# Order of two groups of transfers at the start of an attention and two-MLP kernel

### What does this kernel compute?

```python
q_assign = argmax(einsum('bhsd,hcd->bhsc', q_n, c_n), -1)      # B=2 H=8 S=768 D=64, 16 clusters
k_assign = argmax(einsum('bhsd,hcd->bhsc', k_n, c_n), -1)      # q_n, k_n, c_n: normalized
mask = q_assign[:, :, :, None] == k_assign[:, :, None, :]
scores = where(mask, q @ k.T / sqrt(D), -1e9)
x = softmax(scores) @ v                                        # heads side by side: 1536 x 512
h = x @ moe_w_in;   x = softplus(h) @ moe_w_out                # 512 -> 2048 -> 512
h = x @ moe2_w_in;  out = rational(h) @ moe2_w_out             # cubic over quadratic
```

### What was edited?

The transfer of the first head's q mask rows, with its wait for the masks, is put ahead of the loads of the next pair's raw q and k (384 KB each) in SyncE's order. Nothing else differs.

```diff
             load_raw(0)
             place(0, 0)
+            place_masks(0, 0)
             next_raw(0)
-            place_masks(0, 0)
             stage_piece(0, w1[0])
             place(1, 0)
             place_masks(1, 0)
```

### What did one profiled run look like?

One profiled execution on the slowest core, in us unless ns is written; L12 is line 12 of the kernel. 1 busy time (PEld: TensorE's weight loads), 2 busy tenths in 40 slices (PEclk: granted clock), 3 DMA queues, 4 the chain that ended last, 5 costly groups with the idle time before them and its releaser, 6 DMA issues.

```text
span 785.8 us, 13626 instructions
## 1 busy us (share of the span) xinstructions
PE 767.1 (98%) x4370; PEld 676.0 (86%) x4370; DVE 539.3 (69%) x1026; ACT 487.1 (62%) x972; POOL 264.1 (34%) x287
## 2 busy tenths in 40 slices
PE   5799999999999999999999999999999999999997
PEld 3677777777777999999999999999899899899896
DVE  4888988888875643433433365598888888888876
ACT  2788888888774333433433443477777777777774
POOL 2555654655545930000000145642222222222222
PEclk9899999999999999999999999999999999999999
DMA  7667556746612410000000034310000001001001
GB/s 190 132 167 188 142 128 175 179 105 170 147 35 75 114 41 1 1 1 1 0 0 0 14 120 125 102 41 1 0 6 36 1 0 40 0 0 40 0 0 40
DMA packets 24465, 50.26 MB, mean 64 GB/s; under 512 B 3952, under 2 KB 6000, under 8 KB 24432
## 3 DMA queue, kind: packets, MB, share of 16 engines
q1 hardware_dynamic: 24400, 49.81, 24.5%
q10 hardware_dynamic: 32, 0.05, 0.0%
HBM read 26.25 MB, written 3.15 MB: 37 GB/s over the span
## 4 chain that ended last, share of the span: by engine, by line
PE 93%; DVE 3%; DMA 1%; ACT 1%; SPq 1%; issue 0%; POOL 0%; DVEq 0%; ACTq 0%
PE bank_s L1093 33%; PE bank_t L1050 17%; PE bank_o L1050 17%; PE bank_o L988 8%; PE bank_t L970 8%; PE bank_s L944 8%; DMA q_op<-q_lo 1%; PE bank_o L920 1%; DMA raw_k<-in_kT 1%; PE bank_o L937 0%; DVE neg_max L703 0%; DVE q_lo L672 0%; PE bank_o L928 0%; ACT probs L479 0%; DVE el_q L853 0%
## 5 line engine op out<-in xcount | busy, mean ns | idle before, releaser
L419 POOL TENSOR_TENSOR g_lo<-el_q,g_hi 128x384 fp32r<-128x384 f32 x64 | 65.2, 1019 | 198.9 <-ACT g_hi L605 198.9
L353 POOL TENSOR_SCALAR probs<-probs,row_inv 128x768 f32<-128x768 f32 x96 | 85.9, 908 | 91.3 <-DVE row_inv L716 91.3
L703 DVE TENSOR_REDUCE neg_max<-bank_s 128x1 f32<-128x768 f32 x96 | 87.3, 951 | 6.2 <-PE bank_s L944 6.2
L479 ACT ACTIVATE probs<-bank_s,neg_max 128x768 f32<-128x768 f32 x96 | 85.8, 899 | 9.0 <-DVE neg_max L703 8.8
L970 PEld LDWEIGHTS bank_t<-ident,probs 128*128 128x128 f32 x576 | 66.3, 142 | 26.6 <-POOL probs L353 12.8
L1050 PE MATMUL bank_t<-x_hi,win_lo 128*128 (+1 forms) x256 | 86.1, 336 | 0.0
L1050 PE MATMUL bank_o<-x_hi,win_lo 128*128 (+1 forms) x256 | 86.1, 336 | 0.0
L1050 PE MATMUL bank_t<-x_hi,win_hi 128*128 (+1 forms) x256 | 85.9, 336 | 0.0
L1093 PE MATMUL bank_s<-g_hi,wout_hi 128*128 128x384 f32 x256 | 85.9, 336 | 0.0
L1050 PE MATMUL bank_t<-x_lo,win_hi 128*128 (+1 forms) x256 | 85.9, 336 | 0.0
L1050 PE MATMUL bank_o<-x_lo,win_hi 128*128 (+1 forms) x256 | 85.9, 336 | 0.0
(11 more groups left out here) (117 smaller groups left out, 1646.6 us busy)
## 6 DMA issues: line engine op xcount, KB each, us to landing
stage<-in_w SPq DMA_DIRECT2D x32, 256.0 KB, 2.9
stage<-in_m SPq DMA_DIRECT2D x32, 256.0 KB, 2.7
k_op<-k_hi SPq DMA_DIRECT2D x32, 192.0 KB, 3.1
q_op<-q_hi SPq DMA_DIRECT2D x16, 384.0 KB, 4.4
raw_q<-in_qT SPq DMA_DIRECT2D x8, 384.0 KB, 3.3
raw_k<-in_kT SPq DMA_DIRECT2D x8, 384.0 KB, 4.0
k_op<-k_lo SPq DMA_DIRECT2D x16, 192.0 KB, 4.8
q_op<-q_lo SPq DMA_DIRECT2D x16, 192.0 KB, 5.3
```

The costliest lines, as they stand in the source:

```text
L353: pool.tensor_scalar(probs[:, t % 4], probs[:, t % 4], row_inv[:, t % 4:t % 4 + 1], 1.0, ALU.mult, ALU.mult).then_inc(normed, 1)
L419: pool.tensor_tensor(g_lo[:, f % NG], el_q[:, f % 4], g_hi[:, f % NG].bitcast(F32), ALU.subtract).then_inc(r_ready, 1)
L479: act.activation(probs[:, t % 4].rearrange("p (i n) -> p i n", i=2), bank_s[:, 2 * (t % 2):2 * (t % 2) + 2, 0:HALF], ACT.Exp, bias=neg_max ...
L703: dve.tensor_reduce(neg_max[:, t % 4:t % 4 + 1], bank_s[:, 2 * (t % 2):2 * (t % 2) + 2, 0:HALF], mybir.AxisListType.XY, ALU.max, negate=Tr ...
```

### What were the times without the change?

| what | before |
|---|---|
| median of 3 runs | 786.45 us (785.19 to 787.46) |
| profiled execution, its time | 787.84 us |
| profiled execution, its span | 785.8 us |
| busy, TensorE / VectorE / ScalarE / GpSimd | 767.1 / 539.3 / 487.1 / 264.1 us |
| chain that ended last, share of TensorE / VectorE / DMA | 93% / 3% / 1% |
| share of the DMA engines, 9 to 24 us, by window | 0.97 to 1.05 |
| share of the DMA engines, 24 to 26 us and 26 to 28 us | 0.81 and 0.02 |
| granted TensorE clock, 9 to 24 us | 1.00 |
| granted TensorE clock, 24 to 26, 26 to 32, 32 to 36 us | 0.94, 0.50, 0.92 |

### What was expected?

Where the change acts, the prediction took TensorE as not yet saturated: transfers bound the first pair, and later engines wait for TensorE. It summed 786.45 + 1.4 (idle queue) - 0.3 (caught up) = 787.5 us, between 785.4 and 789.3.

### Faster or slower?

The edit hardly moved the run time (+0.33%).

| what | before | after |
|---|---|---|
| median of 8 runs | 786.15 us (784.93 to 787.46) | 788.80 us (787.03 to 789.97) |
| profiled execution, its time and span | 787.84, 785.8 us | 787.95, 785.9 us |
| mean granted TensorE clock, median over the runs | 0.998 | 0.996 |

The ratio is 1.0033 (95% interval 1.002 to 1.0045): the kernel is slower by 2.65 us, 1.6 to 3.5 us by the interval. (The clock before is that of 53 later runs of the same kernel, with medians of 786.45 and 786.22 us.)

What follows compares the result with a forecast made beforehand.

Steps and rivals of the forecast that it cites:

- the wait for the mask rows, 1.19 us, would go: TensorE after its warm-up, 16.92 to 18.12 us: mask rows land before 16.92 us at best, and 1.19 us disappear.
- only some 0.5 us of this would be left: TensorE's next pair's cluster scores, put near 18.9 us: they need the raw operands, leaving about 0.5 us of the gain.
- the queue would be idle for 1.4 us: Transfers after the first placement, finished near 14.5 us: raw operands issued only from 14.1 us, queue idle about 1.4 us.
- the placement would slip by as much: Second head's placement, landing at 24.22 us before: slips by the idle 1.4 us, to about 25.6 us.
- the gain would be swallowed by the wait for the exponentials: TensorE before the scores at 26.10 us: its existing 0.97 us wait swallows the gain, so the loss reaches the end.
- some 0.3 us should be caught up in later gaps: Gaps later in the kernel: some 0.3 us of the 1.4 us loss is recovered.
- a longer wait would cost more at half clock: Stretch beginning at 26.10 us: lengthened by about 4 us of half-speed work, for some 789.5 us; strongest way to clearly slower.
- the likeliest case: Whole kernel: 787.5 us expected; a time within 0.3% of the kernel before was given chance 0.79.
- the sum's last: Whole kernel: 786.45 us plus the idle 1.4 us, less 0.3 us caught up, gives 787.5 us.
- The range: Whole kernel: time expected between 785.4 and 789.3 us.
- a slowdown of over 0.3%: Whole kernel: slower than the kernel before by over 0.3%, chance 0.15.

### Why the prediction came out as it did

The main cause of the measured 2.65 us is that the second head's operands were placed later. The loads of the next pair's raw operands stood behind a wait that SyncE had until then used to issue them; 1.4 us of transfers were missing in the 3 us from 12 to 15 us (share of the DMA engines 0.97 before, 0.50 after), and everything behind moved back. ACT has the high part of the next pair's k ahead of the exponentials in its order, and could not make it until that placement had landed; TensorE stood still for the exponentials, 2.85 us instead of 0.97. Moving that one operation behind the exponentials, in both kernels, made them equal: 785.50 and 785.40 us. With TensorE kept at full clock by idle transposes in both, 1.68 us of the difference stayed. The rest, about 1 us, probably went with the clock. The intervals of the two ratios behind this split reach 0.7 us to either side, so the 1.68 us are clear of zero and the 1 us is not.

- That the wait for the mask rows, 1.19 us, would go: right; it is zero after.
- That only some 0.5 us of this would be left at the next pair's cluster scores, since these would wait for the raw operands until about 18.9 us: right. They waited 1.13 us, until 18.57, in an execution whose first loads had landed 0.4 us sooner. In the two traces with the high part of k moved, whose masks were ready at the same time (13.4 us), they started at 18.97 and 18.35 us, 0.62 us apart.
- That the queue would be idle for 1.4 us: right, but partly by luck. It was put together from a first placement finished near 14.5 us and some 2 us from an issue to its first bytes. In the trace after, the queue ran dry at 13.3 us, and bytes moved again by 14.6 us, 1.2 us after the issue of the mask rows at 13.40 (in the trace before, 1.1 us passed between the first placement's issue at 6.58 us and its bytes at 7.7). The two errors nearly cancel.
- That the placement would slip by as much, from 24.22 to 25.6 us: the profiled execution has 24.95, with its first loads 0.4 us sooner (the first high part of k was begun at 5.28 us, after 5.72). At full clock in both kernels the operation that waits for it slipped by 1.61 us, 0.3 of them for masks that were ready later in that execution. Right.
- That the gain would be swallowed by the wait for the exponentials and the loss would reach the end: right. With that wait taken away the changed order was 0.97 us ahead in the trace, though only 0.1 us by the medians.
- That "some 0.3 us should be caught up in later gaps": open. In the two traces at full clock the lateness was 1.61 us at the first product of probabilities and values, and 1.3 us at the end of the span. The medians, 1.68 us apart, show nothing caught up, but can't tell 0.3 us.
- That a longer wait would cost more at half clock, some 2 us: this was given as the way to a clearly slower kernel, and put at nothing in the likeliest case. By the medians that is the larger miss, about 1 us: the mean granted clock fell from 0.998 to 0.996, and filling the waits with transposes gave the changed kernel 1.3 us (788.80, in its first eight runs, to 787.52) and the kernel before only 0.4 (786.22 to 785.84). Runs with the same mean clock point the same way: at 0.996, eleven runs of the kernel before have a mean of 787.32 us and four of the changed one 788.88, 1.56 us more; at 0.997, ten and two are 1.30 us apart.

The step that failed is thus the sum's last: its loss of 1.4 less 0.3 us has no term for the clock. The runs show about 1.7 us for the placement and, less surely, 1 us for the clock. What may have hidden the second was the trace. The profiled execution of the kernel before was itself one with almost 7 us at half clock in the worst place (787.84 us, mean clock 0.994, where 0.998 is usual), so the stretch looked like part of the 786.45 us to which the loss was added. Another execution of the same kernel, with the stretch under the warm-up, had a span of 784.0 us instead of 785.8.

The range held the time; the likeliest case was 1.3 us too low, and a slowdown of over 0.3%, given 15 in 100, is what the median shows, just. The loss is known to some 1 us only: beside all 65 later runs of the kernel before, with a median of 786.45 us, it is 2.35 us.

### What carries over to other kernels?

Where one queue issues for several consumers, a transfer with a late condition holds up all behind it (here the raw operands, from 11.24 to 14.10 us): put it ahead only if what it holds up isn't wanted by something nearer the end. Ending a wait sooner is worth nothing if the engine then waits longer at a later one, so follow each of the moved transfers to the first engine that stands still for it, the ones moved back above all. And before a trace carries a sum of some tenths of a per cent, see whether its own time is an ordinary one: here two profiles of equal length belonged to kernels 2.65 us apart.

### What did the runs show of the hardware?

The half-clock stretch wanders between executions of one program: from about 25.8 to 32.6 us in one trace of the kernel before, from about 14 to 17.6 us in another. In both the clock fell while TensorE, with short work between its waits, stood still: in a wait of 0.97 us behind one of 1.10 us in the first, in one of 1.31 us in the second. In the runs whose waits were filled with transposes the mean clock stayed at 0.999 or above. The Trainium skill, in "TensorE: Matmul & The Clock Gate", Part 1, says of the cold start that the number of cold matmuls varies from run to run; here it is a later stretch that does, as the two traces show.

A queue of its own did not keep a transfer clear of others here. The k mask rows were issued by ACT, on another queue than the raw operands, and these are the DMA issues from 10 to 16 us (KB each, us to landing), before:

```profile
q_op<-clT SPq DMA_DIRECT2D x1, 48.0 KB, 4.0
k_op<-clT ACTq DMA_DIRECT2D x1, 48.0 KB, 4.5
```

and after:

```profile
q_op<-clT SPq DMA_DIRECT2D x1, 48.0 KB, 2.1
k_op<-clT ACTq DMA_DIRECT2D x1, 48.0 KB, 2.7
```

Both gained 1.8 to 1.9 us when SyncE's 768 KB were no longer ahead. The Trainium skill, in "DMA: Bandwidth & Descriptors", under "Issuing engines are not separate DMA queues", has SP and ACT feed the same engines; the 4.5 and 2.7 us agree.
